# Attention and two mixers on one core: the values product as two column tiles

## The edit

In `values`, each pair's product becomes two: head h takes its own 64 value columns as stationary operand and its own 64 queries as moving operand, and writes output partitions 64h to 64h+63 of `tp`, in columns 64h to 64h+63 of the pair's 128. The two unused blocks are no longer written. The moving operand's access pattern gets a head index, in both layouts of `pT`.

```diff
                 if b == 0:
                     pe.wait_ge(*use_free("T", b, blk))
-                    keys = pT[:, g % 2, :].rearrange("k (p n) -> k p n", p=PAIRS)
+                    keys = pT[:, g % 2, :].rearrange("k (p h q) -> k p h q", p=PAIRS, h=2)
                 else:
                     pe.wait_ge(prob_back[g % 2], 64 * back_count(g))
-                    keys = pT[:, g % 2, :].rearrange("k (i p r) -> k p i r", i=4, p=PAIRS)
+                    keys = pT[:, g % 2, :].rearrange("k (h i p r) -> k p h i r", h=2, i=2, p=PAIRS)
                 for p in range(PAIRS):
-                    ins = pe.matmul(tp[:, bank, P * p:P * (p + 1)], window[:, P * p:P * (p + 1)],
-                                    keys[:, p], start=True, stop=True)
+                    for h in range(2):
+                        c = slice(P * p + h * D, P * p + (h + 1) * D)
+                        ins = pe.matmul(tp[h * D:(h + 1) * D, bank, c], window[:, c], keys[:, p, h], start=True, stop=True)
                 ins.then_inc(tp_full, 1)
```

## What the kernel has to compute

```python
scores = scale * np.matmul(q, k.transpose(0, 1, 3, 2))
rel = pos[:, None] - pos[None, :]
mask = (rel >= 0) & (rel < 64)
scores = np.where(mask, scores, -1000000000.0)
attn = np.exp(scores - np.max(scores, axis=-1, keepdims=True))
attn = attn / (np.sum(attn, axis=-1, keepdims=True) + 1e-09)
out = np.matmul(attn, v)                       # the changed product
...
x = _moe_ref(x=x, **moe_kwargs)                # x @ w_in, token mix, gate, @ w_out
return _moe2_ref(x=x, **moe2_kwargs)           # token layers, channel layers, residuals
```

## Where the time went without the edit

| | |
|---|---|
| time, median of 3 | 646.36 us (645.66 to 647.05) |
| profiled execution's own time | 646.47 us |
| its span | 643.9 us |
| granted TensorE clock | 1.00 (2.4 GHz) |

### One profiled run, no edit

How to read it: one execution, slowest core, us unless ns; L and a number is a source line. 1 busy time by engine, 2 the same in 40 slices (tenths; PEclk the granted TensorE clock), 3 DMA queues, 4 the chain that set the end, 5 groups by cost and what they waited for, 6 DMA issues and landing times.

```text
span 643.9 us, 11558 instructions
## 1 busy us (share of the span) xinstructions
PE 635.5 (99%) x3915; PEld 589.4 (92%) x3915; DVE 438.3 (68%) x1079; ACT 300.8 (47%) x738; POOL 140.9 (22%) x238
## 2 busy tenths in 40 slices
PE   7999999999999999999999999999999999999997
PEld 7899999999999999989999989988889988998886
DVE  5887988687776777766473656776756775755534
ACT  6866466343573334743356234453344453333421
POOL 4551337521324321353009500000000000000000
PEclk9999999999999999999999999999999999999999
DMA  8848244486434872346520364242443422522412
GB/s 219 233 76 175 67 137 130 107 184 129 113 110 122 178 135 84 110 131 172 137 77 1 111 147 153 94 137 65 135 162 97 157 74 66 164 66 66 164 34 98
DMA packets 190873, 77.49 MB, mean 120 GB/s; under 512 B 127328, under 2 KB 177056, under 8 KB 190816
## 3 DMA queue, kind: packets, MB, share of 16 engines
q1 hardware_dynamic: 190816, 76.76, 44.8%
HBM read 55.49 MB, written 21.23 MB: 119 GB/s over the span
## 4 chain that ended last, share of the span: by engine, by line
PE 93%; SPq 2%; DMA 2%; DVE 1%; ACT 0%; issue 0%; POOL 0%; DVEq 0%; POOLq 0%
PE ps L1344 68%; PE ps L1455 13%; PE ps L1424 5%; PE ps L1394 4%; SPq L515 2%; PE ps L1524 1%; DMA early<-in_moe_w_spatial_dram 1%; DMA att<-in_q_dram 0%; PE ps L1350 0%; PE ps L1404 0%; PE ps L1470 0%; PE ps L1469 0%; PE ps L1443 0%; DMA out_dram<-front 0%; DVE front L1243 0%
## 5 line engine op out<-in xcount | busy, mean ns | idle before, releaser
L1344 PE MATMUL ps<-arena 128*128 128x512 f32 (+2 forms) x2052 | 386.3, 341 | 0.0
L1344 PEld LDWEIGHTS ps<-arena 128*128 128x128 f32 x2052 | 328.9, 188 | 29.3
L1344 PE MATMUL ps<-att_r,arena 128*128 128x384 f32 x504 | 101.5, 336 | 0.0
L1344 PEld LDWEIGHTS ps<-att_r,arena 128*128 128x128 f32 x504 | 90.1, 188 | 7.0
L1455 PE MATMUL ps<-arena 128*128 128x288 f32 (+1 forms) x560 | 89.4, 316 | 0.0
L1455 PEld LDWEIGHTS ps<-arena 128*128 128x128 f32 x560 | 80.4, 188 | 4.0
L707 POOL TENSOR_SCALAR att<-att,rinv 128x128 f32<-128x128 f32 x144 | 53.2, 388 | 108.9 <-DVE rinv L1045 108.8
L806 ACT ACTIVATE att<-att,nmax 128x128 f32<-128x128 f32 x144 | 55.9, 391 | 28.5 <-DVE nmax L1034 28.2
L917 ACT ACTIVATE xT<-ps 128x384 f32<-128x384 f32 x54 | 26.5, 491 | 56.0 <-PE ps L1344 56.0
L1219 DVE TENSOR_TENSOR arena<-front,arena 128x1792 fp32r<-128x1792 f32 x16 | 32.4, 2024 | 19.6 <-ACT arena L909 19.5
L1034 DVE CUSTOM_DVE_ANT_0 att<-ps,mask 128x128 f32<-128x128 f32 x144 | 33.1, 285 | 11.8 <-PE ps L1394 10.2
(11 more groups left out here) (115 smaller groups left out, 679.9 us busy)
## 6 DMA issues: line engine op xcount, KB each, us to landing
front<-in_moe_w_ch_dram SPq DMA_DIRECT2D x18, 512.0 KB, 4.6
prob_blocks<-att SPq DMA_DIRECT2D x27, 256.0 KB, 2.3
att<-prob_blocks SPq DMA_DIRECT2D x108, 64.0 KB, 2.0
u_scratch<-uy SPq DMA_DIRECT2D x16, 288.0 KB, 3.4
front<-in_moe_w_ch_dram SPq DMA_DIRECT2D x18, 256.0 KB, 2.7
front<-in_moe_w_ch_dram SPq DMA_DIRECT2D x36, 128.0 KB, 3.3
early<-u_rows SPq DMA_DIRECT2D x18, 256.0 KB, 5.2
att<-in_v_dram SPq DMA_DIRECT2D x16, 256.0 KB, 3.3
```

The source lines that it names most:

```text
L1344: ins = pe.matmul(dst, w[a], x[c], start=first and n == 0, stop=last and n == 2, skip_group_check=True)
```

## Timing with the edit

Run time stayed within half a per cent, down by 0.39%.

| | before | after |
|---|---|---|
| median of 14 runs | 646.01 us (645.43 to 647.05) | 643.62 us (641.05 to 645.54) |
| ratio to before | | 0.9961, 95% interval 0.995 to 0.9971 |
| span of the profiled execution | 643.9 us | 642.8 us |
| its own time | 646.47 us | 644.60 us |

The change makes the kernel faster by 2.4 us, 0.39%. The forecast was 639.5 us: the direction is right, the size is about a third of the 6.9 us forecast. The times also spread more than before: 4.5 us instead of 1.6 us. The spread goes with the granted clock: the three runs with a mean of 0.999 or 1.00 took 641.05 to 642.46 us, the eleven with 0.994 to 0.997 took 642.86 to 645.54 us.

What follows compares the result with a forecast made beforehand. TensorE was taken to bound the kernel (busy 635.5 of 643.9 us); the values product falling from 32.2 to 25.3 us saves 6.9 us, giving 639.5 us, with 8 chances in 10 between 630 and 653 us.

Steps and rivals of the forecast that it cites:

- the 6.9 us forecast: Whole kernel: time saved, from 32.2 us down to 25.3 us in the product of probabilities with values.
- its last one: Work around the values product moves earlier by as much as the product saves, 6.9 us; few waits give it back.
- TensorE bounds the kernel, so its time reaches the end almost undiluted: Whole kernel: TensorE is busy 635.5 of 643.9 us, so changes to its values-product time reach the end almost undiluted.
- Serially, 576 half-size passes cost what 288 cost: Values product: run one after the other, 576 passes at about 0.056 us are 32.2 us again, no gain.
- Passes with 64 moving columns and full weights come every 0.088 us: Passes with 64 moving columns but mostly full weights: 0.44 us for five, so both operand sides must shrink.
- Partial overlap, 0.044 us a pass, 25.3 us in all: Values product: two tiles overlap partly, about 0.044 us per pass, 25.3 us in all; complete overlap would save 16 us.
- its rival: Changes between whole array and tiles: no overlap, a drain at each, kernel 653 us; chance 0.33 for slower by over 0.2%.
- A drain of 0.1 us at each of some 60 changes, as the way to the slower side: Changes between whole array and tiles: drains total 6 us, without overlap; with slightly costlier short passes the kernel takes 653 us.
- Few waits exist to give it back: Work around the values product: few waits exist that could give back the 6.9 us saved.

## Review

### Why the forecast had the direction right and the size wrong

The main cause of the 2.4 us gain: the two column tiles run at the same time. A block of values now has 16 passes (records of half-size products on TensorE) and costs 0.47 us instead of 0.89 us, which over 36 blocks is 15.1 us. With both heads put on one tile the block went back to 0.94 us and the kernel took 656.6 us, so the gain is the overlap and not the smaller products. Two costs take most of it away.

- **Way in and out, 9.9 us.** The blocks stand in 29 groups, with full-array work between them. Each group costs about 0.14 us to enter and 0.15 to 0.20 us to leave, together 0.34 us at most. With a full-array product put into the middle of each block, a block paid 0.35 us beyond that product. Products of four shapes showed the cost for fp32 products with 64 stationary columns, on either tile, and not for 128. Blocks and groups leave 15.1 - 9.9 = 5.2 us.
- **A wait and a slower clock in the first batch, about 3 us in the median runs.** After its 205th matmul TensorE stood still for 2.5 us, until 30.14 us into the kernel, and then ran at 1.2 GHz for about 3.4 us. In this profiled execution the first batch, which should have gained 0.7 us, ended 3.84 us late: 4.5 us lost. The medians show less, 5.2 - 2.4 = 2.8 us. With the first batch left untiled the wait was gone, the second batch began at 65.82 us instead of 69.97, and the kernel took 641.07 us; by the ratios that is 2.1 to 2.4 us less, and it goes without the 0.7 us of the first batch's tiles, so 2.8 to 3.1 us were lost. With only its first four blocks untiled the kernel took 640.68 us. How much is lost differs from run to run with the clock: the changed kernel's three runs at a mean clock of 0.999 or 1.00 took 641.05 to 642.46 us, the other eleven, at 0.994 to 0.997, 642.86 to 645.54 us.

The profiled execution's balance: 3.84 us lost in the first batch, 1.09, 1.93 and 1.93 us gained in the next three, 1.1 us in all.

The step of the forecast that failed is its last one, that the work around the product moves earlier by as much as the product shrinks and that few waits exist to give it back. Of the 6.9 us forecast, 1.7 us went because products and stays together save 5.2 us, and about 2.8 us because TensorE came early to a wait that the kernel before doesn't have.

Point by point:

- *TensorE bounds the kernel, so its time reaches the end almost undiluted.* Right for the three later batches, which gained what blocks and groups say; wrong for the first, which ended late.
- *Serially, 576 half-size passes cost what 288 cost.* Right: 0.058 us a pass on one tile, against a forecast of 0.056.
- *Passes with 64 moving columns and full weights come every 0.088 us.* Wrong for products: with 128 stationary and 64 moving columns they took 0.108 us each (16 in 1.73 us). The five instructions behind the 0.088 were transposes of only 64 rows. The conclusion that both sides must shrink holds.
- *Partial overlap, 0.044 us a pass, 25.3 us in all.* The sum was near by luck (16.9 us for 576 passes at 0.0294 us and 9.9 us in and out make 26.8 us). Its parts were not: the overlap is nearly complete, and the drain at each change, which the forecast put into its rival alone, is real and was at nothing here.
- *A drain of 0.1 us at each of some 60 changes, as the way to the slower side.* The drain is larger (29 groups at 0.34 us, 0.17 us a change) and exists beside the overlap, not in place of it.
- *Few waits exist to give it back.* The forecast looked at waits for other engines in the kernel before. The new wait is for none of them, and most likely for TensorE's own code. The first batch's program is longer by 72 matmul records and its blocks are shorter, so TensorE is ready for its 206th matmul at 27.6 us, where the kernel before starts it at 32.07 us, while the rest of the code could be used only at about 30 us.

That it is code that is missing is inferred: the profile names no releaser. Four kernels wait at the 206th matmul, whichever instruction that is, until 29.1 to 30.1 us, and those which come there at 31 us or later do not wait. In each of the five traces with the wait, a 16 KB packet of the DMA queue q8, of the kind "instruction", lands 1.2 to 1.5 us before the wait ends, and q8 has more packets the more matmuls the program has (32 in the whole kernel before, 35 in the kernel after). A kernel with as many instructions in the first batch but without tiles did not wait, since it was too slow to come there early. What sets the time at which this packet comes, 27.7 to 29.8 us in all traces, was not tried.

The Trainium skill, "TensorEngine Tiling (Array Packing)", section "Key Properties", has tiles work in parallel and a change of mode drain the engine. The trace agrees with both for the values: 0.47 us for 0.94 us, and up to 0.34 us per stay. The 64-column fp32r products, at 0.23 us each among full-array ones, and fp32 transposes with 64 stationary columns, at 0.109 us each, show no drain.

The Trainium skill, "Runtime: NRT & Kernel Launch", section "Instruction fetch mechanics", has each engine's code come in blocks of 16 KiB over a DMA queue of its own, with the cost of a block's border mostly hidden. The trace agrees in size and in kind: 35 packets of 16 KB on q8, and one wait without releaser. That one cost 2.5 us, and the slower clock came behind it.

### What to carry to other kernels

Two alternating column tiles halve the time of an fp32 product whose output uses only two of four blocks, but every stay in them cost up to 0.34 us here: a lone block of 0.89 us nets 0.08 us, two side by side 0.50 us. Moving blocks together pays only where nobody waits for the later one: four such moves made the kernel 8.7 us slower, about 3.4 us of it through a slower clock. Where a change multiplies instructions on the engine that bounds the kernel, compare when it reaches the same count of instructions before and after, and try the old form in the stretch ahead of a new wait without releaser: four blocks kept whole gave 640.68 us, 0.96% under the kernel before instead of 0.39%.

### What the runs showed of the hardware that was not expected

- The distance between fp32 passes with 64 stationary and 64 moving columns is 0.058 us on one tile and 0.029 us on two tiles in turn. In runs of eight to one tile, each border between the tiles saves 0.17 to 0.18 us, the time of three passes.
- With 128 stationary columns, 64 moving columns cost as much as 128: 0.108 us a pass (16 in 1.73 us) and 0.112 us (16 in 1.79 us).
- An fp32 product with 64 stationary columns costs about 0.14 us in and 0.15 to 0.20 us out, on either tile and also with 512 moving columns; the same product as fp32r costs neither, nor do fp32 transposes with 64 stationary columns (12 transposes, four of them such, in 1.31 us).
- TensorE stood still at its 206th matmul in five traces, until 29.1 to 30.1 us, each time ending 1.2 to 1.5 us after a 16 KB instruction packet had landed (in the kernel after it landed at 28.61 us).
- After standing still for 2.5 us in the changed kernel, TensorE was granted 1.2 GHz for about 3.4 us; in its second trace, with 2.7 us, for about 6.8 us, the clock falling before the wait was over; with a wait of 3.4 us in the kernel with the moved blocks, for about 6.9 us. After 0.7 us (in two kernels) and 1.8 us the clock stayed at 1.00.
